# Moving two batches of operand transposes and their copies inside the attention slots of a three-stage kernel

### Which function is being tuned?

```python
# q, k, v: (2, 8, 768, 64); centroids: (8, 16, 64)
q_assign = argmax(einsum('bhsd,hcd->bhsc', q_n, c_n), -1)   # q_n, k_n, c_n: normalised rows
k_assign = argmax(einsum('bhsd,hcd->bhsc', k_n, c_n), -1)
mask = q_assign[:, :, :, None] == k_assign[:, :, None, :]
scores = where(mask, q @ k.T / sqrt(64), -1e9)
attn = softmax(scores)
x = (attn @ v) regrouped to (1536, 512)
x = moe(x)       # 8 experts, 512 -> 1024 -> 512
out = ffn(x)     # 512 -> 2048 -> 512
```

### What was edited?

In slots 2 and 3, TensorE makes the operand transposes after the slot's scores instead of before its probability transposes. ScalarE makes the copy that belongs to them after the two probability copies and before the exponential, instead of before the probability copies. Slots 0 and 4 stay as they were (`BATCH_OF` has the keys 0, 2, 3 and 4). No instruction is added or removed. The two slots have this form in heads 0 to 13.

```diff
@@ ScalarE
-                    if s in (2, 3) and ahead >= 2:
-                        copy_operand(h + 2, BATCH_OF[s], u, False)
                     if s == 5 and ahead >= 2:
                         copy_cluster_scores(h + 2)
...
                         act.activation(p_t[:, s % 2, 0, t], pt_ps[:, t], ACT.Copy).then_inc(pth_done, 1)
-                    if s in (0, 4) and ahead >= 2:
+                    if s in BATCH_OF and ahead >= 2:
                         copy_operand(h + 2, BATCH_OF[s], u, False)
@@ TensorE
                 for s in range(QT):
-                    if s in (2, 3) and ahead >= 2:
-                        operands(h + 2, BATCH_OF[s], {2: (oh_done, 2 * h + 4),
-                                                      3: (opa_done, 4 * h + 10)}[s])
                     if s == 1 and ahead >= 1:
...
                         scores(h + 1, s - 2, un, False)
+                    if s in (2, 3) and ahead >= 2:
+                        operands(h + 2, BATCH_OF[s], {2: (oh_done, 2 * h + 4),
+                                                      3: (opa_done, 4 * h + 10)}[s])
                     if s > 0:
                         prob_values(h, s - 1, u, first)
```

### What did one profiled run look like?

The page is one execution under the profiler, slowest core; times in us unless marked ns, Lnnn a source line. Parts: engine busy times, 40 slices in busy tenths (PEclk is TensorE's granted clock), DMA queues, the critical chain, the costliest instruction groups (busy, mean ns, idle before and its releaser), DMA issues.

```text
span 852.0 us, 13649 instructions
## 1 busy us (share of the span) xinstructions
PE 801.8 (94%) x4327; PEld 678.9 (80%) x4328; DVE 434.8 (51%) x767; ACT 398.1 (47%) x787; POOL 345.9 (41%) x342
## 2 busy tenths in 40 slices
PE   4999999999999965999999999999999999999994
PEld 3888888888888854888888888877888888888883
DVE  3777777777777886222122212234445444554442
ACT  3888888888888746222232223212223322332222
POOL 6335554445552106768866857765000100010001
PEclk9999999999999996999999999999999999999998
DMA  4334533323310228689958859674000100010001
GB/s 106 97 106 120 160 95 95 95 58 95 106 46 18 75 67 286 211 293 351 338 200 291 300 197 332 260 241 154 2 0 1 50 1 0 1 50 1 0 1 49
DMA packets 45427, 105.42 MB, mean 124 GB/s; under 512 B 5200, under 2 KB 12880, under 8 KB 44368
## 3 DMA queue, kind: packets, MB, share of 16 engines
q1 hardware_dynamic: 29584, 60.92, 22.1%
q0 software_dynamic: 15808, 44.04, 15.5%
HBM read 92.37 MB, written 6.29 MB: 116 GB/s over the span
## 4 chain that ended last, share of the span: by engine, by line
PE 82%; ACT 8%; issue 4%; DVE 4%; DMA 0%; POOL 0%; ACTq 0%; DVEq 0%; POOLq 0%
PE ps L1458 15%; PE ps L1445 15%; PE ps L1384 13%; PE ps L1404 12%; PE ps L1217 6%; PE ps L1203 3%; PE ps L1233 3%; PE ps L1204 3%; PE ps L1231 3%; ACT qk_t L585 2%; PE ps L1158 2%; PE ps L1394 2%; ACT prob L596 2%; ACT p_t L622 2%; PE ps L1245 2%
## 5 line engine op out<-in xcount | busy, mean ns | idle before, releaser
L392 POOL TENSOR_TENSOR weights<-raw_w,weights 128x2048 fp32r<-128x2048 f32 x34 | 157.1, 4624 | 50.2 <-DMA weights<-in_moe_w 36.0
L1458 PE MATMUL ps<-weights,g_t 128*128 128x512 f32 x576 | 141.2, 394 | 2.5 <-DVE g_t L1130 2.5
L1445 PE MATMUL ps<-y_t,weights 128*128 128x512 f32 x576 | 139.4, 391 | 0.0
L1458 PEld LDWEIGHTS ps<-weights,g_t 128*128 128x128 f32 x576 | 107.3, 188 | 27.3 <-DVE g_t L1130 4.2
L1445 PEld LDWEIGHTS ps<-y_t,weights 128*128 128x128 f32 x576 | 108.1, 188 | 23.9
L899 DVE TENSOR_TENSOR p_t<-ps,p_t 128x384 fp32r<-128x384 f32 x192 | 99.1, 552 | 44.1 <-ACT p_t L622 42.7
L1384 PE MATMUL ps<-weights,x_t 128*128 x456 | 110.7, 399 | 2.8 <-DVE x_t L1063 1.7
L1404 PE MATMUL ps<-weights,h_t 128*128 x456 | 109.6, 396 | 1.7 <-issue 1.7
L558 POOL DMA_INDIRECT out<-y_sb,order_u x12 | 11.8, 982 | 241.9 <-ACT y_sb L768 240.1
L752 ACT ACTIVATE ps<-g_a,half 128x512 f32<-128x512 f32 x48 | 33.2, 692 | 149.7 <-DVE g_b L1125 149.7
L1384 PEld LDWEIGHTS ps<-weights,x_t 128*128 128x128 f32 x456 | 85.3, 190 | 21.1 <-issue 3.5
(11 more groups left out here) (175 smaller groups left out, 1066.1 us busy)
## 6 DMA issues: line engine op xcount, KB each, us to landing
raw_w<-in_moe_w SPq DMA_DIRECT2D x32, 1024.0 KB, 5.6
weights<-in_moe_w POOLq DMA_DIRECT2D x28, 1024.0 KB, 9.1
qk_t<-qk_t SPq DMA_DIRECT2D x32, 192.0 KB, 2.6
raw_w<-in_moe_w_in SPq DMA_DIRECT2D x4, 1024.0 KB, 5.9
weights<-in_moe_w_in POOLq DMA_DIRECT2D x4, 1024.0 KB, 8.7
raw_w<-in_moe_w_out SPq DMA_DIRECT2D x4, 1024.0 KB, 8.2
weights<-in_moe_w_out POOLq DMA_DIRECT2D x4, 1024.0 KB, 11.9
raw<-in_q SPq DMA_DIRECT2D x16, 192.0 KB, 2.8
```

Source lines behind the costliest of these rows:

```text
L392: pool.tensor_tensor(weights[:, unit % 2, 1, c * CHUNK:(c + 1) * CHUNK], low_chunk(unit, c), high_chunk(unit, c).bitcast(F32), ALU.subtrac ...
L1445: last = mm(ps[:, 4 + n % 2, :], wi[:, a, k, f * P:(f + 1) * P], y_ts[g % 2][:, b, k, :], start=(k == 0 and j == 0), stop=(k == KC - 1 and ...
L1458: last = mm(ps[:, t, :], g_t[:, n % 2, a, t * P:(t + 1) * P], wo[:, b, f, :], start=(f == 0 and j == 0), stop=(f == FC2 - 1 and j == 2))
```

### How long did it take before?

| | before |
|---|---|
| median of three runs | 855.03 us (854.67 to 855.89) |
| profiled execution | 853.71 us, span 852.0 us |
| TensorE (PE) busy | 801.8 us, 94% |
| ScalarE (ACT) busy | 398.1 us, 47% |
| VectorE (DVE) busy | 434.8 us, 51% |
| PE busy, 60 to 290 us of the span (attention) | 224.2 of 230 us |
| ACT busy, 60 to 290 us | 194.8 of 230 us |
| chain that ended last | PE 82%, ACT 8%, issue 4%, DVE 4% |

### What did the forecast say?

The prediction took TensorE, busy for almost the whole attention stage and tied to ScalarE's exponentials, as the bound. 14 heads with 2.0 us each gave 28 us, a little less for small waits: 881 us, range 871 to 889.

### Faster or slower?

The kernel now needs 2.7% more time.

| | before | after |
|---|---|---|
| median | 854.85 us (852.41 to 855.89, 4 runs) | 877.41 us (876.1 to 877.98, 4 runs) |
| ratio after / before | | 1.0268, 95% interval 1.024 to 1.0296 |
| profiled execution | 853.71 us, span 852.0 us | 877.28 us, span 875.5 us |
| TensorE busy | 801.8 us, 94% | 805.0 us, 92% |
| ScalarE busy | 398.1 us, 47% | 399.0 us, 46% |

The kernel is 22.6 us slower. In the profiled executions the last exponential starts 23.1 us later and the span is 23.5 us longer, so the loss is made inside the attention stage. The busy times hardly move: no engine got more work.

A forecast was written before the change was run, and what follows sets the result against it.

The forecast's parts named there:

- Taking the transposes away in front of slot 2's scores gains nothing: Slot 2: the scores start at 197.82, behind an exponential that does not move, so moving three transposes gains nothing.
- Slot 2's exponential slips: Slot 2: scores, transposes and copy now precede the next exponential, which starts 0.87 us later than at 198.78.
- Slot 3 does it again, and the output product slips by about 2.0 us: Slot 3: exponential near 203.25 instead of 201.26; TensorE's product, waiting for the output copy behind it, slips about 2.0 us.
- Nothing behind it gives the time back: After slot 3: no TensorE wait is long enough to return the 2.0 us; the rest of the head shifts.
- The sum of the prediction: Attention stage: 14 heads with 2.0 us each, 28 us, a little less if small waits absorb some: 881 us.
- The other side: Slot 2: scores not really held by the exponential, starting up to 0.49 us earlier per head: 848 us; chance faster 0.03.

### Why was the prediction right?

The forecast was 881 us with 871 to 889 as the range; 877.41 us was measured (854.85 before, ratio 1.0268, interval 1.024 to 1.0296).

The main cause: in slots 2 and 3 the operand copy stands directly in front of an exponential in ScalarE's program, and it waits for transposes that TensorE now makes only after the slot's scores. ScalarE waits 0.64 us in slot 2 and 0.50 us in slot 3 in front of the copy; the exponentials start 0.77 and 1.75 us later (counted from slot 2's scores), and TensorE, which needs them, loses 1.62 us in the head that was read; 14 heads with this change give 22.7 us. With the same late transposes, but the copies behind the exponentials, the kernel took 855.33 us against 853.71 before (ratio 1.0015, interval 0.9998 to 1.0032): the loss was gone.

**Taking the transposes away in front of slot 2's scores gains nothing.** Right. The prediction said that an exponential, which does not move, releases these scores. In the changed kernel TensorE waits 0.68 us there, for that exponential.

**Slot 2's exponential slips.** The mechanism was right: scores, then transposes, then the copy, then the exponential. 0.87 us was forecast and 0.77 measured; slot 3's probability transposes slipped by 0.75 us. With slot 2 alone changed the kernel lost 9.9 us.

**Slot 3 does it again, and the output product slips by about 2.0 us.** The mechanism was right, the size too large: slot 3's exponential slipped by 1.75 us and the product by 1.62. This is the mis-sized term. The sum put the copy's start 1.34 us behind slot 2's scores, and 1.34 us was measured; but it let the exponential follow after the copy's whole listed 0.49 us, and in the changed kernel it follows 0.39 us after the copy's start (214.06 to 214.45 us). That is 0.1 us too much in slot 2 and, from slot 3's probability transposes to its exponential (2.45 us forecast, 2.34 measured), the same again in slot 3. And the output product had 0.13 us of its own in hand, which the sum didn't take off: it followed the start of slot 3's exponential by 1.55 us before and by 1.42 us after. The prediction took ScalarE's exponential for what holds the copy of the outputs in the kernel before. There the copy started at 202.24 us, 0.03 us behind the end of TensorE's value products (202.21), and those released it; only in the changed kernel does it follow the exponential directly. With slot 3 alone changed the exponential slipped by 1.0 us and the product by 0.87 us, which shows the same 0.13 us.

**Nothing behind it gives the time back.** Right. 14 times 1.62 us is 22.7 us; 22.6 were measured, and the last exponential of the stage starts 23.1 us later. A whole head, from one output copy to the next, grew from 18.11 to 19.75 us, so no later slot made the slip smaller. The sum of the prediction (28 us, stated as 881 with a little taken off for small waits) was too large by the 0.38 us a head of the point above, not by waits that absorbed it. That the 2 us taken off brought the forecast nearer was luck.

**The other side** was that the scores would start up to 0.49 us earlier in each head, for 848 us. It did not come, since the exponential held them. It does not come where the copies are out of the way either: with the copies behind the exponentials slot 3's probability transposes started 1.86 us after slot 2's scores instead of 2.10, but slot 3's operand transposes then stood behind them, the stretch to the end of the value products grew from 2.29 to 2.57 us, and the whole head took 18.10 us, as before (18.11).

**Which of the two moves cost it.** The prediction did not separate them. The copies moved alone gave 861.44 us (0.33 us a head at the output product, 7.7 us in all). The transposes moved alone gave 899.64 us in one run (854.77 before), since ScalarE then waits 1.39 and 2.09 us in front of the copies with the probability copies behind it. The changed kernel lies between the two: moving the copies as well halves what the late transposes cost, and it does not remove it.

The whole loss rests on an engine that waits in front of one instruction while a later one is ready. In the changed kernel VectorE had ended the row maxima that slot 2's exponential needs at 212.18 us, but the exponential started at 214.45 us, behind the copy. The Trainium skill's page "PSUM — Partial Sum Buffer", section "Engine vs sequencer instructions", calls the queues of ScalarE, VectorE and GpSimdE strict FIFO. The traces agree: with the transposes alone moved, ScalarE sat idle for 2.09 us in front of a copy that started at 211.82 us, with the probability copies that follow it started only afterwards, at 212.21 us, although TensorE had ended the transposes that they read at 210.74 us.

### What carries over to other kernels?

Where two engines work in program order and hand things to each other, don't move a producer back without its consumer (the transposes moved alone cost 44.9 us, with their copies 22.6 us), and place the consumer behind everything that the other engine needs sooner (behind the exponentials, the same late transposes cost nothing measurable). A copy that nothing needs before the next slot must not stand in front of an exponential that the other engine is about to wait for. Before moving work on the busy engine, look at what ends its wait in front of the place that is to be freed: here an exponential did, and taking out transposes of 0.49 us that stood in that wait gained nothing.

### What did the runs show of the hardware?

Two instructions that follow each other on ScalarE overlap in the records: in the changed kernel a copy of 0.49 us starts at 214.06 us and the exponential behind it at 214.45 us. A sum of listed durations is therefore too long by about 0.1 us at each such step.

A wait of GpSimd that grew from 8.8 to 32.5 us had no cost that could be measured: with that wait and the copies behind the exponentials, the kernel took 1.0015 times the time before (0.9998 to 1.0032).

The granted clock of TensorE at the start of a stage differed between kernels whose stage is the same. In the first expert matmuls behind the attention stage, a group of 24 took 5.77 us at a granted clock of 1.00 in the kernel before and 8.57 us at 0.65 with the copies moved alone. Why the clock was lower is open, and a few microseconds between these kernels can come from there.
